# Expert slots: the ReLU row's low part subtracted first, weights ahead of the numbers' load, register reads moved into the products

**Profiler page.** One profiled execution on the slowest core, in us unless ns is written; L12 is line 12 of the kernel. 1 busy time (PEld: TensorE's weight loads), 2 busy tenths in 40 slices (PEclk: granted clock), 3 DMA queues, 4 the chain that ended last, 5 costly groups with the idle time before them and its releaser, 6 DMA issues.

```text
span 639.5 us, 9826 instructions
## 1 busy us (share of the span) xinstructions
PE 585.1 (91%) x2896; PEld 438.4 (69%) x2897; DVE 397.1 (62%) x642; ACT 279.8 (44%) x430; POOL 227.8 (36%) x164
## 2 busy tenths in 40 slices
PE   2789999999999999999999998958999999999984
PEld 0565565655656565888888887847887877877863
DVE  3757898888989847454557676665446654565420
ACT  1254554554545543333536337153445445544310
POOL 4278888798887883001002211110000010001010
PEclk9999999999999999999999999878999999999997
DMA  6788495775959530997000107336665675563100
GB/s 185 168 240 226 126 261 139 233 209 151 254 139 298 170 112 33 354 374 262 1 1 23 62 1 263 145 110 220 212 178 174 198 240 185 180 207 124 33 11 27
DMA packets 49146, 104.32 MB, mean 163 GB/s; under 512 B 7501, under 2 KB 10445, under 8 KB 49104
## 3 DMA queue, kind: packets, MB, share of 16 engines
q1 hardware_dynamic: 41536, 91.57, 46.4%
q10 hardware_dynamic: 5328, 5.91, 3.7%
q0 software_dynamic: 2240, 6.31, 2.5%
HBM read 52.15 MB, written 32.62 MB: 133 GB/s over the span
## 4 chain that ended last, share of the span: by engine, by line
PE 71%; issue 6%; ACT 6%; ACTq 5%; DVE 4%; DMA 3%; SPq 2%; DVEq 0%; POOL 0%; POOLq 0%
PE PS L539 10%; PE PS L527 5%; PE PS L507 4%; PE PS L528 4%; PE PS L612 3%; PE PS L570 3%; PE PS L702 3%; PE PS L572 3%; PE PS L571 3%; PE PS L722 3%; PE PS L613 3%; PE PS L614 3%; PE PS L704 3%; PE PS L703 3%; PE PS L723 3%
## 5 line engine op out<-in xcount | busy, mean ns | idle before, releaser
L1230 ACT ACTIVATE at_PT<-PS 128x384 f32<-128x384 f32 x192 | 84.6, 491 | 105.5 <-PE PS L528 104.9
L1482 POOL TENSOR_TENSOR at_acc<-at_acc,at_PT 128x768 f32<-128x768 f32 x64 | 108.0, 1687 | 10.7 <-ACT at_PT L1230 5.2
L803 DVE TENSOR_REDUCE sb_nm<-PS 128x1 f32<-128x768 f32 x96 | 90.2, 955 | 23.2 <-PE PS L507 18.8
L1160 DVE TENSOR_TENSOR at_W<-at_raw,at_W 128x2048 f32 (+1 forms) x28 | 63.0, 2288 | 62.0 <-ACT at_W L1310 59.1
L1541 POOL DMA_INDIRECT out<-at_yb,sb_to x16 | 15.8, 985 | 196.7 <-DVE at_yb L1172 196.7
L527 PE MATMUL PS<-at_A,at_B 102*128 102x384 f32 x192 | 75.1, 391 | 7.9 <-ACT at_PT L1230 7.9
L1310 ACT ACTIVATE at_W<-at_raw 128x2048 f32 (+1 forms) x32 | 59.9, 1908 | 48.7 <-issue 48.7
L539 PE MATMUL PS<-at_PT,at_V 128*64 128x385 f32 x384 | 68.9, 492 | 2.4 <-ACT at_PT L1230 2.4
L528 PE MATMUL PS<-at_A,at_B 128*128 128x384 f32 x192 | 67.0, 349 | 0.0
L722 PE MATMUL PS<-at_W,at_hTh 128*128 (+1 forms) x128 | 53.1, 415 | 12.8 <-DVE at_hTl L1189 7.6
L507 PE MATMUL PS<-at_B,at_A 76*128 76x384 f32 x192 | 57.6, 389 | 6.8 <-DMA at_B<-at_HB 4.8
(11 more groups left out here) (166 smaller groups left out, 1092.9 us busy)
## 6 DMA issues: line engine op xcount, KB each, us to landing
at_raw<-w SPq DMA_DIRECT2D x32, 1024.0 KB, 6.1
rows_by_expert<-at_blank SPq DMA_DIRECT2D x5, 2570.0 KB, 24.0
rows_by_expert<-at_empty SPq DMA_DIRECT2D x4, 1542.0 KB, 7.6
at_A<-at_H SPq DMA_DIRECT2D x32, 192.0 KB, 2.7
rows_by_expert<-at_empty SPq DMA_DIRECT2D x11, 514.0 KB, 4.6
at_B<-at_H SPq DMA_DIRECT2D x28, 192.0 KB, 3.6
at_stg<-w_solu SPq DMA_DIRECT2D x16, 256.0 KB, 4.2
at_XS<-rows_by_expert ACTq DMA_DIRECT2D x16, 256.0 KB, 2.6
```

The lines of the kernel that those rows point to most:

```text
L803: dve.tensor_reduce(nm[:, col:col + 1], slot(h, j), AX.XY, ALU.max, negate=True).then_inc(s_nm, 1)
L1230: fn(PT[:, kt, g, 0:HALF], PS[:, STB + g, 0:HALF], ACT.Exp, scale=SCALE).then_inc(s_exp, 1)
L1482: pool.tensor_tensor(total, PT[:, 0, :, 0:HALF] if kt == 1 else total, PT[:, kt, :, 0:HALF], ALU.add).then_inc(s_acc, 1)
```

**Old kernel.**

- median of 3 runs: 638.51 us (637.33 to 639.87)
- profiled execution, its own time: 641.4 us
- its span in the profile: 639.5 us
- TensorE matmul busy: 585.1 us (91%)
- VectorE busy: 397.1 us (62%)
- ScalarE busy: 279.8 us (44%)
- TensorE idle ahead of line 722, 456 to 603 us: 4.9 us, 7 times

**Computes.**

```python
logits = x @ w_gate
e_idx = np.argmax(logits, axis=1)
...
for e in range(E):                       # 8 experts
    mask = e_idx == e
    h = np.maximum(x[mask] @ w1[e], 0.0)     # 512 -> 1024
    ye = h @ w2[e]                           # 1024 -> 512
    out[mask] = gate_w[mask, None] * eom[mask, e, None] * ye
```

**Modification.** In each slot, VectorE subtracts the low part of the ReLU row before it finishes the last slot's result, where it was after. ScalarE issues the load of a slot's row numbers and factors (`load_meta`) after the weight copies, where it was before them. TensorE reads expert and place of a slot once for both halves of `up`, ahead of its first half, and those of `down` between the second and third block of the second half; these reads now stand outside the branches of the last four slots.

```diff
@@ -725,10 +725,14 @@
                     if f == FB - 1:
                         m.then_inc(e_o, 1)
 
+            def expert_of(s):
+
+                return (pe.value_load(exi[0:1, ds(s, 1)], min_val=0, max_val=E - 1),
+                        pe.value_load(pai[0:1, ds(s, 1)], min_val=0, max_val=1))
+
             def place_of(s, ready):
 
-                e = pe.value_load(exi[0:1, ds(s, 1)], min_val=0, max_val=E - 1)
-                place = pe.value_load(pai[0:1, ds(s, 1)], min_val=0, max_val=1)
+                e, place = expert_of(s)
                 pe.wait_ge(w_ready, 4 * e + ready)
                 return place
 
@@ -757,18 +761,25 @@
             def one_slot(s, c, first, left):
 
                 if left > 0:
+                    e, place = expert_of(s + 1)
                     with when(s + 1):
-                        up(s + 1, 0, place_of(s + 1, 2))
+                        pe.wait_ge(w_ready, 4 * e + 2)
+                        up(s + 1, 0, place)
                 with when(s):
                     turn_h(s, first)
                 if left > 0:
                     with when(s + 1):
-                        up(s + 1, 1, place_of(s + 1, 2))
+                        up(s + 1, 1, place, range(2))
+                e, now = expert_of(s)
+                if left > 0:
+                    with when(s + 1):
+                        up(s + 1, 1, place, range(2, KB))
                 if left > 1:
                     with when(s + 2):
                         turn_rows(s + 2, c, False)
                 with when(s):
-                    down(s, c, place_of(s, 4), first)
+                    pe.wait_ge(w_ready, 4 * e + 4)
+                    down(s, c, now, first)
 
             one_slot(1, 1, True, 9)
             with pe.Fori(1, PLAIN // 2) as i:
@@ -1182,11 +1193,11 @@
 
             def one_slot(s, c, first, left):
 
-                with when(s - 1):
-                    finish(s - 1, 1 - c, first or (isinstance(s, int) and s <= 2))
                 with when(s):
                     dve.wait_ge(e_evA, s + 1)
                     dve.tensor_tensor(two_banks(hTl), PS[:, 2:4, :], two_banks(words(hTh)), ALU.subtract).then_inc(e_evD, 1)
+                with when(s - 1):
+                    finish(s - 1, 1 - c, first or (isinstance(s, int) and s <= 2))
                 if left > 1:
                     with when(s + 2):
                         rows_turned(s + 2, False)
@@ -1434,14 +1445,14 @@
                 if left > 1:
                     with when(s + 2):
                         rows_turned(s + 2, False)
-                if left > 0:
-                    with when(s + 1):
-                        load_meta(s + 1, 1 - c, first)
                 with when(s):
                     slot_weights(s, (2, 3))
                 if left > 0:
                     with when(s + 1):
                         slot_weights(s + 1, (0, 1))
+                if left > 0:
+                    with when(s + 1):
+                        load_meta(s + 1, 1 - c, first)
 
             slot_weights(1, (0, 1))
             one_slot(1, 1, False, 9)
```

**Effect.** New time over old: 0.9936, so faster.

| | before | after |
|---|---|---|
| median time, measured side by side | 639.74 us (637.33 to 640.65) | 634.55 us (632.43 to 636.16) |
| ratio, 95% interval | | 0.9936 (0.9919 to 0.9953), so 3.0 to 5.2 us faster |
| profiled execution, time / span | 641.4 / 639.5 us | 632.9 / 631.1 us |
| twelve slots, from the transposes of rows in slot 1 to those in slot 13 | 153.84 us | 147.20 us |
| from VectorE's copy of the last result's row numbers to the end of the span | 8.47 us | 9.72 us |

The account below looks back on a forecast made before the run. TensorE was taken to bound the slots, its only listed wait being for VectorE's subtraction. 638.5 - 4.6 (wait removed) + 0.2 (reads at the end) = 634.1 us, range 632.2 to 637.0, with chance 0.69 of faster.

Parts of the forecast that it names:

- The bottleneck and the mechanism: Slots with new weights: TensorE waits up to 1.29 us for VectorE's late subtraction; both new orders take work off that path.
- The gain in the slots: Second product for the ReLU row's low part: nearly all of TensorE's 4.9 us wait over seven slots goes, counted 4.6.
- The shares: Path to the subtraction: 0.7 us from VectorE's order, an estimated 0.9 from ScalarE's, together 1.6 against a 1.29 us wait.
- moving TensorE's reads: TensorE in the slots: its register reads already run ahead of its matmuls, so moving them should bring nothing.
- The rival that the forecast named: Reads between matmuls cost about 0.4 us in each of 16 slots, trailing reads 1.5 us: 642 us; chance of slower 0.03.
- The cost at the end: Four empty slots read seven register pairs, mostly hidden behind the last matmuls and GpSimd's closing drain; 0.2 us counted as loss.

**Why the prediction was right.**

The kernel became faster by 0.64% (0.47 to 0.81%), 634.55 us where 638.5 - 4.6 + 0.2 = 634.1 was forecast: 4.6 us for a wait in the slots that would go, 0.2 us for register reads added at the end. The main cause is that TensorE no longer waits, in the slots with new weights, for VectorE's subtraction: twelve slots, from the transposes of the rows in slot 1 to those in slot 13, took 153.84 us before and 147.20 after, 6.64 us less, and ran at the steady pace of the matmuls, 12.27 us a slot. Both orders changed without TensorE's part gave the same 147.20 us and 0.9883 of the time before (0.9854 to 0.9912). ScalarE's order, which brings the weights to VectorE sooner, alone gave 147.85 us and so nearly all of it.

- **The bottleneck and the mechanism were right.** The forecast said that VectorE was late because its weight chunks, and then the scaling of the last result, stood ahead of the subtraction, and that the two new orders would remove the wait. No such wait is left between 456 and 603 us, and in a slot with new weights (549 to 556 us after the change) VectorE now stands idle for 0.39 us between the weight chunks and the subtraction.
- **The gain in the slots was sized too small: 4.6 us forecast, 6.64 measured.** The step that was off is taking the 4.9 us that the waits view lists as all that was lost. Starts of one instruction from slot to slot show the rest: a slot with 0.81 us listed (536.92 to 550.22) lasted 13.30 us, 1.03 us more than the steady 12.27. A listed idle time begins only where the record ahead of it ends. Here that is the record of the rows' four transposes, 0.60 us long, while in a slot without a wait the second product starts 0.35 us after their start. So each of the seven stalls hides 0.25 us, 1.75 us together, and 4.94 + 1.75 = 6.69 us comes within 0.05 us of the 6.64 measured. The Trainium skill says in Perfetto Trace Analysis, section Tensor Engine Instruction, that a matmul's end in the profile is computed and not observed. The records here overlap, which fits, but no run here shows how their ends are made.
- **The shares were sized wrongly.** The forecast had 0.7 us a slot from VectorE's order and an estimate of 0.9 from ScalarE's, as a sum. From the start of ScalarE's copy of the turned rows to that of its first weight copy it took 4.03 us on average in the twelve slots before (3.28 to 4.72) and 2.56 after (2.09 to 3.25), so the weights came 1.47 us sooner and not 0.9. In the slot with 4.72 us the load with its register read took 1.1 us of that, and one register read behind it took 1.00 us where most take 0.28; reads of 0.79 to 1.04 us stood there in five of the twelve slots before, and none above 0.53 us in those after. Why some reads are slow wasn't tried. Alone, VectorE's order took 3.66 us off the twelve slots (150.18) and ScalarE's 5.99 (147.85). That is 9.65 together, against 6.64 for both: the two orders remove the same wait, and what one has removed the other can't.
- **That moving TensorE's reads brings nothing in the slots was right.** With TensorE as before and both orders changed, the twelve slots took 147.20 us, as with the whole change. The rival that the forecast named gave 642 us: reads between the matmuls that cost 0.4 us a slot, and an end 1.5 us later. Its first half fell, as the slots with TensorE's part alone took 153.28 us against 153.84; its second half came near, with 1.25 us measured.
- **The cost at the end was sized too small: 0.2 us forecast, 1.25 measured.** TensorE's reads of expert and place stand outside the branches after the change, so the four empty slots run seven pairs of them. The forecast took these to last some 9 us and to hide behind GpSimd's closing drain. They come 2.2 us apart and last some 14 us in all: two reads of 0.7 us each, and 0.8 us more. The 19 branches that TensorE's queue ran among them, some 0.2 us each, make 3.9 us, about 0.6 of the 0.8 us a pair; the forecast left them out. TensorE came to its closing drain at 630.9, where GpSimd's had ended at 629.36. With the reads of the last slots back in their branches the stretch from the copy of the last numbers to the end fell from 9.72 us to 8.18; with TensorE's part alone it was 9.62 and the kernel ran at 1.002 of before (1.0001 to 1.0040).

So the forecast time was met partly by luck, by two errors that cancel in part: 6.64 gained and 1.25 lost make 5.4 us where 4.4 were forecast, and the times give 3.0 to 5.2. The best forms measured leave the end as it was: 631.57 us (0.9895 of before) with the reads of the last slots kept in their branches, 631.55 (0.9883) with both orders and TensorE left alone, 632.56 (0.9905) with ScalarE's order alone; their intervals don't tell them apart. The first two are 2.6 and 3.4 us under the whole change by these ratios, where the end explains 1.5; the intervals allow for that, and the rest stays open.

**What to carry to other kernels.**

Measure a stall on a pipelined engine by the distance between starts of one recurring instruction, with and without the stall, and not by the idle time listed. Two remedies for one wait aren't added: price each alone and cap the sum at the loss, and look first at the earliest late link, here ScalarE's weight copies behind a small load and its register read. When reads or other sequencer work are moved out of a branch, count what the untaken cases now execute, branches between them included, and whose arrival ends the program.

**What the runs showed of the hardware.**

**A longer idle time for register reads went with half of TensorE's clock.** Before slot 1's first product, TensorE reads four flags and then an expert and a place. In the profile before, it stood idle there for 2.27 us and then ran at the lower level (a granted clock of 0.5 is 1.2 GHz) until about 436 us; in the profile after it idled 1.09 us and stayed at 2.4 GHz. In the timelines, before and then after:

```profile
432.26 0.53 PE L702 MATMUL PS<-at_W,at_xsh 128*128 x1 [2.27 <-issue]
```

```profile
430.85 0.49 PE L702 MATMUL PS<-at_W,at_xsh 128*128 x1 [1.09 <-issue]
```

From the transposes of slot 1's rows to those of slot 2's, both ahead of the twelve slots, it took 11.41 us before (428.01 to 439.42) and 8.64 after (427.77 to 436.41). The change isn't the cause: the run with the reads of slots 15 to 19 back in their branches, whose program is the same up to there, shows the long form (2.30 us), and so does the one with both orders changed and TensorE as before (2.25 us); those with one part alone show the short one (1.05 us with VectorE's order, 0.95 with ScalarE's, 1.41 with TensorE's part). The clock in the windows of 429 to 436 us, before and then after, is the third number from the end of each line:

```profile
429.00:436.00 7.00, 4.72 (x15) 3.44 (x14) 5.09 (x3) 2.80 (x3) 0.00 (x0) 0.76 0.67 219
```

```profile
429.00:436.00 7.00, 5.91 (x27) 4.58 (x26) 5.09 (x3) 2.40 (x3) 0.00 (x0) 1.00 0.78 282
```

These 2.77 us are the larger part of what the profiled spans differ by beyond the stretches compared above. What decides between the two forms wasn't tried.

**A register read is dear for its size.** Each load of one number takes 0.30 us on TensorE's queue, and the next follows 0.7 us later (629.3 and 630.0 us for the last pair after the change). The Trainium skill gives a floor of about 600 ns for a `tensor_load` in DMA: Bandwidth & Descriptors, section Latency and other measured facts, and doesn't say what it was measured on. By the start-to-start distance this trace comes near it, by the load's own record it is half.

**GpSimd's closing drain takes 2.36 us** in every run here, where those of the other engines take 7 to 17 ns. After the change it hid 2.36 of the 3.9 us by which TensorE came to the end after GpSimd (630.9 against 627.0).
